# A fused attention and two feed-forward stages: TensorE's loop with its first round inside, w_out prepared without GpSimd, and repeated products

### What does this kernel compute?

```python
def _attn_ref(q, k, v, mem_k, mem_v):            # q: 4 x 8 x 768 x 64
    for c in range(nc):                          # 24 chunks of 32 queries
        ...
        q_c = q[:, :, c_start:c_end]
        k_ctx = k[:, :, l_start:r_end]           # 16 to the left, 8 to the right
        k_full = np.concatenate([mem_k, k_ctx], axis=2)
        v_full = np.concatenate([mem_v, v_ctx], axis=2)
        scores = scale * np.matmul(q_c, k_full.transpose(0, 1, 3, 2))
        ...
        out[:, :, c_start:c_end] = np.matmul(a, v_full)      # a: softmax

def _moe_ref(x, phi, w1, w2):                    # x: 3072 x 512, 8 experts, 4 slots each
    logits = x @ phi
    ...
    slot_input = d.T @ x                         # d: softmax over tokens
    for e in range(E):
        h = np.maximum(slot_input[e] @ w1[e], 0.0)
        slot_out[e] = h @ w2[e]
    ...
    return c @ slot_out                          # c: softmax over slots

def _moe2_ref(x, w_in, w_out, g_ln):             # w_in: 512 x 1024
    h = x @ w_in
    ...
    solu = h * sm                                # sm: softmax(h)
    ...
    ln = (solu - mu) / np.sqrt(var + 1e-06) * g_ln
    return ln @ w_out
```

### What was edited?

TensorE's loop has nine passes in place of eight and an opening ahead of it; in the first, only `scores(0)` is done, under nested conditions. Some waits move and semaphores get offsets. The last batch's logits are begun ahead of the last transposes. The second weights in two of the slots are loaded in four pieces each. All of w_out's high parts are made by ScalarE and all low parts by VectorE. `turning` repeats a product of constants into a bank that nobody reads, at seven points.

```diff
         def wait_weight(pe, n):
             if n < RS:
                 pe.wait_ge(w_first, 16 * PIECES)
+            elif n in (RS + 4, RS + 5):
+                pe.wait_ge(w_loaded[n], 16 * DC)
             else:
                 pe.wait_ge(w_loaded[n], 16)
 
+        XT_AHEAD, X_AHEAD, P_AHEAD, E_AHEAD, V_AHEAD = 4, 3, 2, 1, 16
...
-            for n in range(RS + 4, 2 * E):
+            for c in range(DC):
+                if c < DC - 1:
+                    sp.wait_ge(w_part, c + 1)
+                else:
+                    sp.wait_ge(w_used, 2)
+                for n in (RS + 4, RS + 5):
+                    cols = slice(c * F1, (c + 1) * F1)
+                    sp.dma_start(slots[slot_of[n]][:, cols], w2[n - E, :, cols]).then_inc(w_loaded[n], 16)
+            for n in range(RS + 6, 2 * E):
 
                 before = max(m for m in range(n) if slot_of[m] == slot_of[n])
...
-            for c in range(W_DVE, FC2):
-                pool.wait_ge(wout_in[c // (FC2 // 2)], 16)
-                pool.tensor_scalar(wraw[:, c, :], wraw[:, c, :], g_sb[:, c:c + 1], None, ALU.mult)\
-                    .then_inc(w_scaled, 1)
             pool.wait_ge(h_ready, 1)
             stage(2, 0)
-            for c in range(W_DVE, FC2):
-                pool.wait_ge(w_scaled, c - W_DVE + 1)
-                pool.wait_ge(w_high, c + 1)
-                pool.tensor_tensor(Wl[:, c, :], wraw[:, c, :], Wh[:, c, :].bitcast(F32), ALU.subtract)\
-                    .then_inc(w_low_pool, 1)
 
...
-                    if c < W_DVE:
-                        act.wait_ge(wout_in[c // (FC2 // 2)], 16)
-                        act.activation(Wh[:, c, :], wraw[:, c, :], ACT.Copy, scale=g_sb[:, c:c + 1])\
-                            .then_inc(w_high, 1)
-                    else:
-                        act.wait_ge(w_scaled, c - W_DVE + 1)
-                        act.activation(Wh[:, c, :], wraw[:, c, :], ACT.Copy).then_inc(w_high, 1)
+                    act.wait_ge(wout_in[c // (FC2 // 2)], 16)
+                    act.activation(Wh[:, c, :], wraw[:, c, :], ACT.Copy, scale=g_sb[:, c:c + 1]).then_inc(w_high, 1)
 
...
-            prepare(0, W_DVE + 1)
+            prepare(0, 4)
...
-                    prepare(W_DVE + 1, FC2)
+                    prepare(4, FC2)
...
                     centre(0, 0)
-                    w_lows(1, W_DVE - 1)
+                    w_lows(1, 3)
                 elif isinstance(i, int) and i == 1:
                     low(1, 0, 0)
-                    w_lows(W_DVE - 1, W_DVE)
+                    w_lows(3, 5)
                     product(1, 1)
                     centre(1, 1)
                     low(1, 1, 0)
+                    w_lows(5, FC2)
...
-            pe.wait_ge(kw_set, 2)
-            scores(0)
-            pe.wait_ge(fixed_in, 16)
-            pe.wait_ge(kw_set, 4)
-            pe.wait_ge(shifted, 1)
-            with pe.Fori(0, 8) as k:
-
-                scores(1)
-                with pe.If((k % 2) * 8 + k >= 11):
-                    logits(k // 2, k * 2)
-                q = (k * 15) // 8
+            with pe.Fori(0, 9) as k:
+
+                m = (k * 15 + 7) // 16
+                done = (k * 3) // 8
                 with pe.If(k >= 1):
-                    pe.wait_ge(slot_out, k // 4 + (k * 11) // 64 + 1)
-                    pe.wait_ge(xT_out, q)
-                    wait_pv(q, 1, k * 16)
-                    turn_x(0)
-                    pv(1)
-                with pe.If((k % 2) * 8 + k >= 11):
-                    turn_logits(k // 2, q)
-                m = (k * 15 + 6) // 16
-                turn_p(k * 2, 0, m * 4 + 6, m * 2 + 2)
-
-                with pe.If(k < 7):
+                    pe.wait_ge(fixed_in, 16)
+                    pe.wait_ge(kw_set, 4)
+                    pe.wait_ge(shifted, 1)
+                    scores(1)
+                    with pe.If(k >= 2):
+                        with pe.If(((k + 1) % 2) * 8 + k >= 12):
+                            logits(done, k * 2)
+                        pe.wait_ge(slot_out, (k * 3 + 3) // 8)
+                        pe.wait_ge(xT_out, k * 2)
+                        pe.wait_ge(x_done, k * 2)
+                        turn_x(0, k * 2, k * 16)
+                        pv(1)
+                        with pe.If(((k + 1) % 2) * 8 + k >= 12):
+                            turn_logits(done, k * 2 + 1)
+                    turn_p(k * 2, 0, m * 4 + 2, m * 2)
+
+                with pe.If(k < 8):
+                    pe.wait_ge(kw_set, 2)
                     scores(0)
                 with pe.If(k >= 1):
-                    pe.wait_ge(xT_out, k * 2)
-                    wait_pv(k * 2, 0, k * 16 + 16)
-                    turn_x(1)
-                with pe.If(k < 1):
-                    wait_pv(0, 0, 16)
-                pv(0)
-                turn_p(k * 2 + 1, 1, m * 4 + 8, m * 2 + 3)
-                with pe.If((k % 2) * 8 + k >= 11):
-                    with pe.If(k == 5):
-                        slots_of(1, k * 2, (k // 2) * 4)
-                    with pe.If(k % 4 == 3):
-                        slots_of(0, k * 2, (k // 2) * 4)
+                    with pe.If(k >= 2):
+                        pe.wait_ge(xT_out, k * 2 + 1)
+                        pe.wait_ge(x_done, k * 2 + 1)
+                        pe.wait_ge(l_out, k // 2)
+                        turn_x(1, k * 2 + 1, k * 16)
+                    with pe.If(k < 2):
+                        wait_pv(0, 0, 16)
+                    pv(0)
+                    turn_p(k * 2 + 1, 1, m * 4 + 4, m * 2 + 1)
+                    with pe.If(((k + 1) % 2) * 8 + k >= 12):
+                        with pe.If(k == 6):
+                            slots_of(1, k * 2 + 2, done * 4)
+                        with pe.If(k % 4 == 0):
+                            slots_of(0, k * 2 + 2, done * 4)
 
             wait_pv(15, 1, 16 * 8)
             pv(1)
             pe.wait_ge(slot_out, B - 1 + 1)
-            pe.wait_ge(xT_out, 14 + 1)
+            pe.wait_ge(xT_out, 14 + XT_AHEAD)
             turn_x(0)
-            pe.wait_ge(x_done, G)
-            pe.wait_ge(xT_out, 15 + 1)
+            for c in range(DC - 2):
+                logits_part(lt_bank(B - 1), c)
+            pe.wait_ge(x_done, G + X_AHEAD)
+            pe.wait_ge(xT_out, 15 + XT_AHEAD)
             turn_x(1)
-            for c in range(DC):
+            for c in range(DC - 2, DC):
                 if c == DC - 1:
-                    pe.wait_ge(xT_out, G + 1)
+                    pe.wait_ge(xT_out, G + XT_AHEAD)
                 last = logits_part(lt_bank(B - 1), c)
...
+                        if grp == 0 and c < DC - 1:
+                            last.then_inc(w_part, 1)
...
+            def turning(times):
+
+                for _ in range(times):
+                    pe.matmul(psum[:, 7, 0:2 * P], ident, fixed[:, 0:2 * P], start=True, stop=True)
+
             pe.wait_ge(h1_picked, 4)
             for e in range(E):
                 n = E + e
+                if n == 2 * E - 2:
+                    turning(3)
                 if n < 2 * E - 1:
                     wait_weight(pe, n)
                 w = weight(n)
                 for c in range(FC1):
                     if n == 2 * E - 1 and c % (FC1 // 2) == 0:
+                        turning(1 + 2 * (c // (FC1 // 2)))
                         pe.wait_ge(w_last[c // (FC1 // 2)], 16)
                     j = c % 4
                     last = pe.matmul(psum[j * NS:(j + 1) * NS, 6, :], h1z[:, e, c, :], w[:, c, :],
                                      start=(e == 0 and c < 4), stop=(e == E - 1 and c >= 4), skip_group_check=True)
                 last.then_inc(w_used, 1)
+            turning(2)
             pe.wait_ge(y2_out, 1)
             pe.wait_ge(ct_out, NG)
             for c in range(DC):
                 last = pe.matmul(psum[:, 2, c * NS:(c + 1) * NS], Y2[:, c * P:(c + 1) * P], fold[:, 0:NS], start=True,
                                  stop=True)
             last.then_inc(so_mm, 1)
+            turning(1)
             pe.wait_ge(so_out, 1)
...
+            turning(2)
             def h_product(i, p):
...
-                            if c < W_DVE:
-                                pe.wait_ge(w_low, c + 1)
-                            else:
-                                pe.wait_ge(w_low_pool, c - W_DVE + 1)
+                            pe.wait_ge(w_low, c + 1)
...
+                    if isinstance(i, int) and i == 1:
+                        turning(9)
                     pe.wait_ge(uc_ready, i)
```

More of the change, by code:

```diff
@@ L156, in program @@
         w_used = sem("w_used")
+        w_part = sem("w_part")
         h1_relu, h1_turned, h1_picked, z_filled = sem("h1_relu"), sem("h1_turned"), sem("h1_picked"), sem("z_filled")
@@ L162, in program @@
         win_in = [sem(f"win_in{n}") for n in range(2)]
-        w_scaled, w_low_pool = sem("w_scaled"), sem("w_low_pool")
-        W_DVE = 4
         wout_in = [sem(f"wout_in{h}") for h in range(2)]
@@ L286, in _ @@
         def _(pool):
```

(51 more changed lines are left out.)

### Where does the old version spend its time?

One profiled execution on the slowest core, in us unless ns is written; L12 is line 12 of the kernel. 1 busy time (PEld: TensorE's weight loads), 2 busy tenths in 40 slices (PEclk: granted clock), 3 DMA queues, 4 the chain that ended last, 5 costly groups with the idle time before them and its releaser, 6 DMA issues.

```text
span 349.5 us, 11160 instructions
## 1 busy us (share of the span) xinstructions
PE 295.7 (85%) x4588; PEld 217.5 (62%) x4588; DVE 183.2 (52%) x292; ACT 155.9 (45%) x264; POOL 103.6 (30%) x233
## 2 busy tenths in 40 slices
PE   1158779888887699976748999999999999999996
PEld 1147556556664333511226888888888888888884
DVE  0425555565563474001297767755765775677550
ACT  1113434536354311300384556556556655655641
POOL 4113434244322000000295422422332242233220
PEclk9999989999999999999669999999999999999999
DMA  7939999999989999999400100010010001001001
GB/s 310 385 112 317 420 421 390 371 419 419 397 302 379 420 383 416 431 420 399 184 0 2 57 35 30 30 60 30 30 53 37 30 30 60 30 30 54 36 32 60
DMA packets 14607, 70.08 MB, mean 201 GB/s; under 512 B 1536, under 2 KB 1664, under 8 KB 12928
## 3 DMA queue, kind: packets, MB, share of 16 engines
q1 hardware_dynamic: 14592, 69.87, 50.5%
HBM read 63.58 MB, written 6.29 MB: 200 GB/s over the span
## 4 chain that ended last, share of the span: by engine, by line
PE 65%; DMA 14%; issue 6%; DVE 5%; ACT 4%; POOL 4%; SPq 0%; POOLq 0%; DVEq 0%; ACTq 0%
PE psum L916 37%; DMA qk<-in_qk_dram 9%; PE psum L930 6%; DMA w_in_sb<-in_w_in_dram 5%; PE psum L835 4%; PE psum L665 4%; PE psum L894 3%; POOL kW L309 2%; PE psum L673 2%; PE psum L746 2%; DVE Wl L600 1%; PE psum L704 1%; PE psum L885 1%; PE psum L867 1%; ACT xT L386 1%
## 5 line engine op out<-in xcount | busy, mean ns | idle before, releaser
L916 PE MATMUL psum<-Wh,utH 128*128 128x512 f32 x192 | 76.9, 401 | 1.1 <-DVE utL L592 1.1
L916 PE MATMUL psum<-Wl,utH 128*128 128x512 f32 x192 | 75.0, 391 | 0.0
L916 PE MATMUL psum<-Wh,utL 128*128 128x512 f32 x192 | 74.7, 389 | 0.0
L592 DVE TENSOR_TENSOR utL<-psum,utH 128x512 fp32r<-128x512 f32 x48 | 33.1, 691 | 52.0 <-ACT utH L459 52.0
L443 ACT ACTIVATE e_sb<-psum,negmax 128x1024 f32<-128x1024 f32 x24 | 26.7, 1114 | 37.5 <-DVE negmax L612 37.5
L916 PEld LDWEIGHTS psum<-Wh,utH 128*128 128x128 f32 x192 | 36.1, 188 | 8.6 <-DVE utL L592 2.0
L916 PEld LDWEIGHTS psum<-Wl,utH 128*128 128x128 f32 x192 | 36.0, 188 | 7.7
L916 PEld LDWEIGHTS psum<-Wh,utL 128*128 128x128 f32 x192 | 36.1, 188 | 6.7
L481 DVE TENSOR_REDUCE nmax<-psum 128x12 f32<-128x768 f32 x16 | 15.3, 957 | 40.8 <-PE psum L665 40.8
L352 POOL TENSOR_TENSOR st<-ssq,cst 128x1 f32<-128x1 f32 x24 | 4.6, 190 | 96.2 <-ACT junk L463 96.2
L665 PE MATMUL psum<-kW,qk 64*32 64x64 f32 x1536 | 21.3, 251 | 13.1 <-POOL kW L310 7.0
(11 more groups left out here) (116 smaller groups left out, 412.7 us busy)
## 6 DMA issues: line engine op xcount, KB each, us to landing
qk<-in_qk_dram SPq DMA_DIRECT2D x16, 784.0 KB, 7.0
vW<-in_v_dram SPq DMA_DIRECT2D x16, 780.0 KB, 6.2
ring<-in_w_dram SPq DMA_DIRECT2D x24, 512.0 KB, 7.4
slot<-in_w_dram SPq DMA_DIRECT2D x6, 2048.0 KB, 13.1
ring<-in_w_dram SPq DMA_DIRECT2D x3, 2048.0 KB, 14.6
out_dram<-o_sb SPq DMA_DIRECT2D x24, 256.0 KB, 2.0
slot<-in_w_dram SPq DMA_DIRECT2D x2, 1024.0 KB, 12.8
w_in_sb<-in_w_in_dram SPq DMA_DIRECT2D x2, 1024.0 KB, 17.2
```

The source lines that it names most:

```text
L592: dve.tensor_tensor(utL[:, pp, cs, :].rearrange("p c t -> p (c t)"), psum[:, 4 + half, :], utH[:, pp, cs, :].bitcast(F32).rearrange("p c t ...
L916: last = pe.matmul(psum[:, 6 + p, :], a[:, p, c, :], w[:, c, :], start=(c == 0 and a is utH and w is Wh), stop=(c == FC2 - 1 and w is Wl))
```

### What were the times without the change?

| what | value |
|---|---|
| time, median of 3 runs | 351.21 us (350.97 to 353.92) |
| profiled execution, its own time | 351.25 us |
| its span | 349.5 us |
| TensorE busy | 295.7 us, 85% |
| VectorE busy | 183.2 us, 52% |
| ScalarE busy | 155.9 us, 45% |
| GpSimd busy | 103.6 us, 30% |
| moved by the transfers | 70.08 MB, mean 201 GB/s |

### Did it help?

The edit saved 1.3% of the run time.

The changed kernel takes 347.3 us (median; 344.47 to 348.23) beside 351.09 us (350.38 to 356.86) for the kernel before on the same chips. The ratio is 0.9868, 95% interval 0.9833 to 0.9904: 4.6 us faster, 3.4 to 5.9. The profiled execution took 345.52 us, with a span of 343.6 us against 349.5 us before. It is one of the quicker ones, so differences read from this trace (5.9 us in all) are a little larger than the typical gain.

A forecast was written before the change was run, and what follows sets the result against it. Transfers bound it to 168 us, then a TensorE, ScalarE and VectorE chain to 187.8 us, then TensorE from 190 us. Gains of 3.7, 0.3 and 4.0 us, less 1.0 overlap: 351.2 - 7.0 = 344.2 us, range 340.5 to 348.3.

The forecast's parts named there:

- TensorE's stalls in its first rounds: After the first exponential, inside the next scores and value products: 5.5 us of stalls, leaving a 5.8 us transfer hole.
- I count 3.7 us: First rounds: gain from round 0 in the loop removing the stall inside the scores and much of the others.
- The split loads give 0.3 us.: Transfers of the second expert weights: loading them in pieces was to gain 0.3 us.
- The clock: From 167.4 us, granted 0.66 until 185 us: repeated products should keep it up, gaining 1.9, 0.9 and 0.7 us.
- Folding products 1.9 us less: After w_in: the folding products, 3.73 us, should take half with the clock kept up, 1.9 us less.
- Second half of the w_in product 0.9 less: End of the w_in product: its second half, 1.92 us, should gain 0.9 us with the clock kept up.
- First transposes 0.7 less: After w_in: the first transposes should take 0.7 us less with the clock kept up.
- One preparation fewer on ScalarE, 0.5: After w_in: one preparation fewer on ScalarE ahead of the exponential was to gain 0.5 us.
- Fillers that overrun, 0.5: After w_in: fillers that run longer than the wait they fill were to cost about 0.5 us.
- About 2 us back: After w_in: without GpSimd beside them, two low parts and a centring on VectorE should be 2.0 us shorter.
- From 190 us on TensorE is full and unchanged: Last stretch: TensorE is busy throughout from 190 us, so no gain or loss was counted there.
- 1.5 us for the added low parts: VectorE after w_in: two low parts before the second tile's product instead of one, more behind it, 1.5 us longer.

### Why was the prediction right or wrong?

The prediction was 344.2 us, 7.0 us faster; measured were 347.3 us, 4.6 us faster. The direction was right, and the mechanisms that it gave for the gain are in the traces. The gain was forecast too large by 2.4 us: two later steps, told below, gave back 2.1 and 2.0 us, and an early gain larger than forecast made up for part of that.

**The main cause of the gain.** The prediction said that TensorE's stalls in its first rounds hold up the transfers, and that they shrink when the first pair's scores are done inside the loop. They do: the blocks of TensorE's code arrive earlier, while data are still on their way. Four blocks come before 28 us in both kernels. In the kernel before they come between 15 and 16, 19 and 21, 23 and 25, and 27 and 28 us; in the changed one between 2 and 6, 9 and 11, 11 and 13, and 15 and 16 us. So one comes while TensorE waits for the first queries, and the others before the third pair's keys are ready at 16.81 us. From those keys to the end of that pair's scores it then takes 3.4 us, where the kernel before took 7.6 us. The transfers, which set the end up to 168 us, have no hole from 18 to 26 us any more (share 0.27 before, 0.92 after), and the load of the sixth pair's queries goes out 4.3 us earlier. With the old loop put back into the changed kernel the share was 0.36 again, and the ratio to before 0.9936 instead of 0.9868, 2.4 us; with the new loop alone in the old kernel it was 0.9913, 3.1 us.

That it is the fetching of code is borne out by the old loop with an empty pass between the first scores and the second: with that jump over a body not yet run, TensorE stood still for 10.86 us and the kernel was 2.4% slower. An added trip alone doesn't help, then, at that place. The Trainium skill ("Runtime: NRT & Kernel Launch", Instruction fetch mechanics) says that an engine's code comes in blocks of 16 KiB by its own transfer queue, and that a taken branch whose target isn't at hand makes it wait for the target's block. The rows agree in part: each of the first packets is 0.02 MB, and in the kernel before the first two come at the stalls of 5.59 and 2.03 us. The fourth comes where no pause over 1 us follows, and no row names which block a stall waited for.

**"I count 3.7 us" for the stalls.** The prediction added 2.72 us before the first transposes, 2.03 us inside the scores and 0.76 us inside the value products. The early gain was 4.3 us. The 2.72 us were read from the chain as beginning after ScalarE's exponential at 15.45 us. But five of the six transposes wait only for the first pair's exponential, done at 11.50 us, and the last one also for the third pair's keys, ready at 16.00 us. TensorE stood for 5.59 us before them, so the sum was too low. The stall inside the scores went as said, 3.00 us stand ahead of the second scores in its place, and 0.46 us are left at the value products.

The step that failed is the next, unspoken one: that what is won at 25 us is still there at the end of the transfers. At the last value load 2.1 us were left. Most was lost between the load of the sixth pair's queries and that of the last pair's: 59.9 us before, 61.7 us in the changed kernel, with a transfer share of 1.01 from 30 to 90 us in both. The new loop does have longer pauses before a pass's first scores (0.86 to 0.88 us instead of 0.41 to 0.47), but the changed kernel with the old loop put back took 62.0 us for that stretch as well, so they don't explain it, and no run shows what does. From there to the last value load the kernel before took 14.0 us, the changed one 14.4 us. In that stretch the loads wait for TensorE's value products. The other four traces with the new loop took 14.5 to 16.6 us there, with shares of 0.56 to 0.79 from 98 to 106 us against 0.83 before, so a hole there can cost more than in the changed kernel's own trace.

**"The split loads give 0.3 us."** This term was mis-sized: from the last value load to the folding products, the changed kernel took 63.5 us and the same with whole weights 64.7 us, so 1.2 us. With the loop alone the transfers' share from 122 to 130 us was 0.80, against 0.99 with all of the change; with whole weights it was 0.93. That a queue which is ahead comes sooner to buffers that the first experts' products still hold, and that the pieces let it go on, fits these shares but is argued.

**The clock.** The prediction expected the repeated products to hold it. Folding products 1.9 us less: 3.73 to 1.93 us. Second half of the w_in product 0.9 less: 1.94 us before, and 1.94 us for both halves together after. First transposes 0.7 less: 1.97 to 1.09 us, a little more than said. One preparation fewer on ScalarE, 0.5: it took 0.62 us, but the exponential then waited 0.35 us for VectorE's maximum. Fillers that overrun, 0.5: none seen; after the nine repeated products, 4.05 us, TensorE still waited 0.68 us. Without the repeated products the clock fell to 0.50 from 160 to 165 us, the stage from the folding products to the second tile's transposes took 1.6 us more, and the one ahead of it, from the last value load, 1.0 us more, which the prediction had not counted. In the time of the whole kernel little was left of that, 346.8 us against 347.3, with a ratio 1.1 us the other way, both inside their intervals.

**"About 2 us back" on VectorE without GpSimd.** Shown for the instructions: the pair of low parts behind the first centring took 1.41 us instead of 3.43, and that centring 0.75 instead of 1.33. The Trainium skill ("SBUF — State Buffer", Who interferes with whom) says that a VectorE instruction with two inputs in SBUF contends with a GpSimd instruction that reads SBUF. The trace agrees for the low parts, which have two inputs there, 1.41 us instead of 3.43.

**"From 190 us on TensorE is full and unchanged", and 1.5 us for the added low parts.** This is the other failed step. From the folding products to the second tile's transposes 3.6 us were won, but the last three low parts (1.99 us) stand on VectorE ahead of the third tile's maximum. ScalarE runs the third tile's exponential ahead of the second tile's high part, so that one waited for them too, and TensorE stood 1.71 us before the second tile's products with w_out. From the second transposes to the end it took 163.7 us, against 161.7 us before. With that maximum ahead of the low parts it was 162.4 us and the kernel took 345.55 us (ratio 0.9829, whose interval covers the changed kernel's 0.9868). The prediction charged 1.5 us for all added low parts and put nothing for the stretch from 190 us on. Whether taking GpSimd out of w_out's preparation was worth it at all was not tried by itself: it wins some of the 3.6 us and causes the 2.0 us.

### What carries over to other kernels?

An engine that waits for its first data can use the time to fetch its code: have it make its first trip through the loop then. A jump over a body that it hasn't fetched is dear where its data are already there; whether an empty trip would do while it still waits was not tried. When an early hole in a saturated queue is closed, follow the gain along the loads behind it, since half of it was gone here 75 us later; look too at where the queue next waits for buffers or products. Work taken off a helper engine must be placed by what waits behind it on the new engine, not by whether its own result is in time.

### What did the runs show of the hardware?

The size of a code stall was not expected. A block of 0.02 MB came in about 1 us (its queue had 6.1% of the 16 engines from 15 to 16 us in the kernel before, so one engine for 0.98 us), and TensorE stood still for 5.59 us around that one. The stall of 2.03 us fell where the share of the transfers was 0.01, that of 5.59 us where it was 1.00; whether busy transfers make it longer, two stalls cannot tell. The empty pass made one of 10.86 us, with two blocks in it and about 2 us of waiting for VectorE. After 28 us of the kernel before, and after 16 us of the changed one, no further block comes on that queue until 112 us or later, so the loop body was not fetched again in its later passes.

Executions of the same kernel differ more than the stages explain: 344.5 to 348.2 us for the changed one. Parts that are identical code differ as well: the last value load was issued between 100.76 and 104.63 us in the five traces with the new loop. No run shows what makes the difference, so one below 1 us was read from the stage that it touches and not from the whole.
